# Order of the loads in attention: q and k of a pair ahead of the values of the pair before, the second weights behind the values

**Profiler page.** One profiled execution on the slowest core, in us unless ns is written; L12 is line 12 of the kernel. 1 busy time (PEld: TensorE's weight loads), 2 busy tenths in 40 slices (PEclk: granted clock), 3 DMA queues, 4 the chain that ended last, 5 costly groups with the idle time before them and its releaser, 6 DMA issues.

```text
span 2204.3 us, 31827 instructions
## 1 busy us (share of the span) xinstructions
PE 2170.4 (98%) x11658; PEld 1969.6 (89%) x11658; DVE 813.7 (37%) x1691; ACT 492.9 (22%) x1064; POOL 372.3 (17%) x416
## 2 busy tenths in 40 slices
PE   7899999999999999999999999999999999999999
PEld 6788899899899899899899899999999888898998
DVE  4553432332222222222222222222222355655655
ACT  4553011011011011011011011011011143543543
POOL 5441220202012020202112020202112020202000
PEclk8999999999999999999999999999999999999999
DMA  3321110101010010101010010101010000100001
GB/s 99 113 72 35 39 39 0 38 0 38 0 38 19 19 38 0 38 0 38 0 38 19 19 38 0 38 0 38 0 38 19 20 22 17 39 0 19 0 29 57
DMA packets 32609, 61.50 MB, mean 28 GB/s; under 512 B 21040, under 2 KB 21040, under 8 KB 27440
## 3 DMA queue, kind: packets, MB, share of 16 engines
q1 hardware_dynamic: 32560, 60.84, 8.3%
HBM read 56.12 MB, written 4.72 MB: 28 GB/s over the span
## 4 chain that ended last, share of the span: by engine, by line
PE 95%; DVE 1%; POOL 1%; DMA 1%; SPq 1%; issue 0%; ACT 0%; POOLq 0%; DVEq 0%
PE bank L475 44%; PE bank L488 30%; PE mix_bank L488 15%; PE mix_bank L424 3%; PE bank L405 1%; PE bank L385 1%; DVE h_lo L935 1%; DMA raw<-in_wB 0%; PE mix_bank L497 0%; ACT h_hi L684 0%; DVE h_gate L949 0%; POOL q_lo L331 0%; POOL k_lo L319 0%; PE bank L437 0%; DMA k_raw<-in_kT 0%
## 5 line engine op out<-in xcount | busy, mean ns | idle before, releaser
L475 PE MATMUL bank<-xT_hi,w_hi 128*128 (+1 forms) x1920 | 643.9, 335 | 3.2 <-DVE h_lo L935 3.2
L475 PE MATMUL bank<-xT_hi,w_lo 128*128 (+1 forms) x1920 | 642.2, 334 | 0.0
L475 PE MATMUL bank<-xT_lo,w_hi 128*128 (+1 forms) x1920 | 641.9, 334 | 0.0
L634 ACT ACTIVATE h_hi<-bank 128x384 fp32r<-128x384 f32 x384 | 188.9, 492 | 1360.7 <-PE bank L475 1360.7
L870 DVE SCALAR_TENSOR_TENSOR h_lo<-bank,h_hi 128x384 fp32r<-128x384 f32 x384 | 214.0, 557 | 577.3 <-ACT h_hi L634 577.3
L488 PE MATMUL bank<-w_hi,h_lo 128*128 128x512 f32 x960 | 374.8, 390 | 0.0
L488 PE MATMUL bank<-w_lo,h_hi 128*128 128x512 f32 x960 | 374.6, 390 | 0.0
L488 PE MATMUL bank<-w_hi,h_hi 128*128 128x512 f32 x960 | 374.4, 390 | 0.0
L475 PEld LDWEIGHTS bank<-xT_hi,w_hi 128*128 128x128 f32 x1920 | 360.5, 188 | 7.5 <-DVE h_lo L935 3.3
L475 PEld LDWEIGHTS bank<-xT_lo,w_hi 128*128 128x128 f32 x1920 | 360.5, 188 | 2.1
L475 PEld LDWEIGHTS bank<-xT_hi,w_lo 128*128 128x128 f32 x1920 | 360.4, 188 | 0.0
(11 more groups left out here) (101 smaller groups left out, 1454.7 us busy)
## 6 DMA issues: line engine op xcount, KB each, us to landing
raw<-in_wA SPq DMA_DIRECT2D x20, 1024.0 KB, 4.7
raw<-in_wB SPq DMA_DIRECT2D x20, 1024.0 KB, 4.7
k_raw<-in_kT SPq DMA_DIRECT2D x16, 288.0 KB, 3.2
q_raw<-in_qT SPq DMA_DIRECT2D x16, 288.0 KB, 3.6
out<-y SPq DMA_DIRECT2D x18, 256.0 KB, 2.0
vv<-in_v SPq DMA_DIRECT2D x32, 128.0 KB, 2.4
vv<-in_v SPq DMA_DIRECT2D x32, 16.0 KB, 2.6
wg_raw<-in_wg SPq DMA_DIRECT2D x1, 16.0 KB, 2.2
```

Of the source, the lines that this page charges most:

```text
L475: last = nc.tensor.matmul(h_bank(f)[:, 0:TOK], w[:, buf, c, fs], x[:, c, cols], start=(c == 0 and s == 0), stop=(c == KC - 1 and s == 2))
L634: nc.scalar.activation(h_hi[:, j, f, :], h_bank(f)[:, 0:TOK], ACT.Relu).then_inc(h_hi_ok, 1)
```

**Old kernel.**

| what | us |
|---|---|
| median of three runs | 2206.4 |
| the profiled execution, time | 2206.07 |
| the profiled execution, span | 2204.3 |
| TensorE (PE) busy | 2170.4 (98%) |
| VectorE busy | 813.7 (37%) |
| ScalarE busy | 492.9 (22%) |
| GpSimd (POOL) busy | 372.3 (17%) |
| `raw<-in_wA` and `raw<-in_wB`, 1024 KB each, median from issue to landing | 4.7 |
| `k_raw<-in_kT`, 288 KB each, the same | 3.2 |
| `q_raw<-in_qT`, 288 KB each, the same | 3.6 |

**Task.**

```python
B, H, S, D = 4, 8, 576, 64        # attention: batch, heads, sequence, head size

def reference(q, k, v, w_gate, w1, w2, w_in, w_out):
    rel = pos[:, None] - pos[None, :]
    scores = (q @ k.transpose(0, 1, 3, 2)) / np.sqrt(D) - slopes * abs(rel)
    scores = np.where((rel >= 0) & (rel < 128), scores, -1e9)   # window of 128
    x = softmax(scores) @ v                       # (2304, 512) after transposition
    P = sinkhorn(exp(x @ w_gate - max), steps=8)  # (2304, 8)
    out = sum(P[:, e:e+1] * (np.maximum(x @ w1[e], 0) @ w2[e]) for e in range(8))
    h = out @ w_in                                # (2304, 2048)
    return (h * np.cos(h)) @ w_out                # (2304, 512)
```

**Patch.** SyncE's order of issues changes, and nothing else. Loads of q and k run one pair ahead of the values' loads, and the load of the second weights (`wB`, unit 0) comes after the values of pair 9 instead of before them. The load of q and k of pair 1 comes ahead of the first weights' load.

```diff
             load_pair(0)
             load_v(0)
             sp.dma_start(wg_raw[:, :, :].rearrange("p c e -> p (c e)"), wg[:, :]).then_inc(wg_in, 16)
+            load_pair(1)
             load_unit(wA, 0)
             for m in range(1, BLOCKS):
-                load_pair(m)
+                if m + 1 < BLOCKS:
+                    load_pair(m + 1)
+                load_v(m)
                 if m == BLOCKS // 2 + 1:
                     sp.wait_ge(w_split, 1)
                     load_unit(wB, 0)
-                load_v(m)
```

**Estimate beforehand.** Attention was taken as bound by TensorE except where it waits for GpSimd's split of q and k. Terms 5.5 + 3.9 + 0.5 - 1.4 = 8.5 us took 2206.4 to 2214.9 us, range 2209 to 2220.

**Outcome.** The kernel needs nearly the same time, 0.42% more.

The changed kernel takes 2219.8 us (median of 8 runs, 2214.08 to 2220.89); the kernel before, run beside it, takes 2208.84 us (median of 8, 2204.82 to 2212.71). The ratio is 1.0042 with a 95% interval of 1.0028 to 1.0057: slower by 0.42%, some 9 us. That is the distance of the means (2218.1 and 2208.8 us); the medians lie 11 us apart, since the single times of both kernels fall near two levels.

The account below looks back on a forecast made before the run.

Parts of the forecast that it names:

- the first weights' term: At pair 1: first weights behind its q and k land near 13.4 us, 3.9 us later, all lost to TensorE.
- the clock's: On TensorE: idle time may keep the granted clock low a little longer, about 0.5 us.
- The wait at pair 9: Second weights leave at about 104.8 instead of 96.0, so TensorE starts pair 9 at about 115.3, 5.5 us later.
- The gain of reading q and k a pair ahead: At the other pairs: q and k come a pair earlier, winning only 1.4 us of TensorE's waits for GpSimd's split.

Follow-up runs that it names:

- the first four experiments: Kernel before with q/k read-ahead only (2205.31 us), second weights late only (2215.73), pair 1 ahead of first weights only (2211.89); changed kernel with TensorE multiplying ones (2212.86).

**Why the prediction was right, and which of its terms was off.**

**The main cause.** The second weights' load (the first tile of `wB`, 1 MB) was put behind the load of the values of pair 9, and those values may only be loaded once pair 7's have been used (`mixed`). The load left at 107.10 us instead of 96.01, GpSimd could split the first half chunk of these weights at 112.46 instead of 104.32 and q and k of pair 9 only behind that, and TensorE, which needs that split to score the pair, stood idle for 12.57 us ahead of pair 9 instead of 6.77. (A pair is one of attention's 16 blocks; the split is GpSimd's work of cutting an operand into a high and a low part.) With that move alone in the kernel before, the kernel took 2215.7 us, 0.30% more than before (interval 0.15 to 0.44%), with a wait of 12.48 us. With the load instead issued in front of the values of pair 8, and all else as changed, the wait was gone and the kernel took 2200.3 us, 0.41% less than before.

**The direction and the total.** Forecast were 8.5 us more (0.39%); the measured ratio is 0.42% more (0.28 to 0.57%), or 9 us, and the median of 2219.8 us lies just inside the range of 2209 to 2220. The mechanism is right, and so is the total, but the first weights' term was too large and the clock's, in the profiled pair, too small. The three moves measured alone give 0.30% (the second weights late), 0.12% (the first weights behind q and k of pair 1) and -0.16% (q and k read ahead), together 0.26%. With 0.15% of uncertainty on each this does not contradict 0.42%, but the times alone do not fix each move's share.

**The wait at pair 9 (forecast 5.5 us more).** The profiles give 5.8 us more. The steps hold too: the load was assumed to follow the last of the values' loads at once and to take the usual 4.7 us with a clear queue, and it took 5.30 (5.21 with that move alone).

**The first weights behind q and k of pair 1 (forecast 3.9 us more).** The direction holds, the size was too large. In the profiled executions the load took 6.88 us, against an assumed 8 and 4.95 before, and TensorE's first matmul of pair 1 came at 17.92 instead of 15.07, 2.9 us later. Even that is partly chance. In the three traced kernels whose first weights go out ahead of pair 1 its first matmul came at 15.07, 15.74 and 17.55, and in the four with q and k of pair 1 in front at 17.92, 18.36, 18.41 and 19.41: 2.4 us later on average. With that move alone the kernel took 2211.9 us, 0.12% more (interval -0.03 to 0.27%), so its share in the whole time is not proved by the times. The Trainium skill, "DMA: Bandwidth & Descriptors", section "Issuing engines are not separate DMA queues", says that transfers started by different engines run on the same 16 DMA engines and interleave. Here all loads come from SyncE; that they share something is in line with the first weights' times, 4.95 to 7.46 us ahead of q and k of pair 1 and 6.88 to 8.27 behind them, but the two ranges overlap.

**The gain of reading q and k a pair ahead (forecast at most 1.4 us).** TensorE's waits of 0.2 to 0.6 us for GpSimd's split are gone from the changed kernel's trace: two waits for that split are left of six. The lag of 2.98 us at pair 4 was 2.34 at pair 8, and 0.75 us more was won from pair 11 to pair 15, 1.4 us in all. But the same short waits are gone, and the same two stretches as short (39.4 us each), where only the second weights' load was moved and nothing was read ahead. So what removed them is not shown. With only q and k read ahead and both weights' loads where they were, the kernel took 2205.3 us, 0.16% less (0.02 to 0.30%): reading ahead collided with nothing.

**The clock (forecast 0.5 us): the term that was mis-sized for the profiled pair.** The prediction said that the idle time may keep the granted clock low "a little longer", and took 0.5 us for it from no row. In the profiled pair of executions the clock stayed at 1.2 GHz for 20 us after pair 9 began, against some 5 before, and pairs 9 and 10 took 27.85 us instead of 21.75: 6.1 us more, as much as the longer wait itself. With TensorE multiplying ones during its wait the clock stayed at 2.4 GHz, the two pairs took 19.71 us, and the rest of the kernel 8.2 us less; the time was 2212.9 us, 0.20% above the kernel before. The Trainium skill, "TensorE: Matmul & The Clock Gate", section "What's actually happening", says that the array's default is 1.2 GHz and that activity releases it. The granted clock agrees in part: it was 0.53 and then 0.50 from the idle stretch on, and 1.00 throughout with the filler, but it also stayed at 0.50 from 127 to 137 us with TensorE busy 10.00 of 10.00 us. The page's section "HAM oscillation — how this bites in real kernels" counts half of the time at the low clock as lost; by that the 20 us would cost an estimated 10 us, and 8.1 were measured (27.85 less 19.71), which decides.

**Why the total came out right all the same.** The 6.1 us belong to those two executions and are not the change's price in every run. The low stretch behind pair 9 was short in two traces (the kernel before, and the one with only q and k read ahead) and long in three, one of them with a wait of only 5.4 us. The whole times mostly fall in two groups. The changed kernel has three runs from 2214.1 to 2215.6 and five from 2219.6 to 2220.9. The kernel before, in the 35 runs beside the first four experiments, has 22 from 2203.7 to 2209.2 and 13 from 2211.3 to 2217.3. The profiled executions with the long stretch lie at the upper end of their kernel's runs, both with the short one in the lower group; one of the long ones comes from a kernel whose ten runs show no clear gap. The two kernels in which TensorE is idle there for 1.4 us at most (the one that multiplies ones, and the one with the second weights in front of the values of pair 8) have one group, 3.8 and 3.5 us wide. That the groups are the two lengths of the low clock is inferred from this, since each trace shows one execution, and the mean granted clock of the single runs does not settle it (0.991 to 0.996 in the changed kernel's lower group, 0.987 to 0.997 in its upper). The lower groups' means lie 8.7 us apart (2214.7 and 2206.0), the upper ones' 7.1 (2220.2 and 2213.1), which is near the sum of waits, 5.8 + 2.9 - 1.4 = 7.3 us. The two sets of runs were not taken side by side. If the inference holds, both kernels have both lengths, and the clock costs the change only as much as it raises the share of long ones. What that share is and whether the change raises it stays open: the upper group has 5 of 8 runs of the changed kernel and 13 of those 35 of the kernel before. The closeness of 8.5 to 9 us is therefore partly luck. The first weights' term was 1.0 us too large by the two profiles, which hides a clock term that may have been too small by an amount that stays open.

**What to carry to other kernels.**

In a queue that issues in program order, a load is not placed by what it needs itself but by the latest wait ahead of it: in the changed kernel the second weights' buffer was free some 27 us before their load left (79.9 against 107.10). Ask of each load which engine's work stands behind its landing, and put the one with the longest tail (here 1.1 us of weights and 4.3 us of the next pair's split, then TensorE) ahead of loads that wait for a buffer. And count an idle stretch of TensorE twice: its length, and the low clock that may follow it, here 1 to 8 us.

**What the runs showed of the hardware that was not expected.**

- After an idle stretch of 5.4 us ahead of pair 9 TensorE spent 20.9 us on the next two pairs with only q and k read ahead (108.13 to 129.01), and 27.8 us with only q and k of pair 1 ahead of the first weights (111.29 to 139.11), where 19.7 are needed at 2.4 GHz. In these runs the length of the low clock does not follow from the length of the wait.
- In the changed kernel TensorE stayed at 1.2 GHz for some 20 us although it was busy 10.00 of 10.00 us between 127 and 137.
- The same 1 MB load took different times in different executions. The first weights took 4.95 and 7.46 us in two kernels that issue the same loads in the same order up to pair 9 (the kernel before, and the one with only the second weights late), and 6.88, 7.38, 8.27 and 7.32 us behind q and k of pair 1. A difference of 1 us at that place cannot be read from one pair of traces.
